# An attention and MLP kernel: every attention item, load and weight piece gets its own place in the engines' lists, k and r are transposed into the score banks, and weight pieces wait in buffers under w2

## What was changed

ORDER becomes a list in which each attention item, each load of w, k, r or v, and each weight piece (its fetch, and its split in two parts) is named at one place: FIRST holds all that comes ahead of the first gating block, and GATING, NORM, TURN and SECOND_MLP give by step what follows it. The items are finer: the scans are scan1 and scan2, apart from the transpose of w; mid makes k_mid and r_mid in one place; mask, bonus, state, ruk and middle are items too. k is transposed into score bank pair_a and r into pair_b, where both used the shared bank turn, or a bank of their own at first. Scores and bv are double. Twelve staging buffers share the place of w2, and GpSimd no longer makes low parts of weights. The first gating product waits for half of w_in only. w_in is read in natural row order and v in one transfer a tile instead of three. The x windows are two instead of three. The key-value product is made by head in 64 x 64 parts. The core of the diff:

```diff
-    WSLOTS = SEQ // G
+    WSLOTS = 2
...
         w1_hi, w1_lo = sb("w1_hi", [P, KD, F2], F32R), sb("w1_lo", [P, KD, F2], F32R)
+        with ExitStack() as before_w2:
+            lent = [before_w2.enter_context(nc.sbuf_tensor(f"lent{i}", [P, G * DM], F32))
+                    for i in range(2 * J2 // G)]
...
-        scores = sb("scores", [P, PAIRS, 2, P])
+        scores = [sb(f"scores{b}", [P, PAIRS, 2, P]) for b in range(2)]
...
-        bv = sb("bv", [P, HD])
-        v_ends = sb("v_ends", [P, PAIRS, 2, 32])
+        bv = [sb(f"bv{b}", [P, HD]) for b in range(2)]
+        v_mid = sb("v_mid", [P, PAIRS, 2, 32])
...
-                    for a in range(KD):
-                        for c in range(0, n, n // 2):
-                            heads = src[:, c:c + n // 2].rearrange("(h d) n -> h d n", d=D)
+                    for c in range(0, n, n // 2):
+                        for a in range(KD):
                             yield (hi[:, a, c:c + n // 2], lo[:, a, c:c + n // 2],
-                                   heads[4 * a:4 * a + 4, 0:32, :] if a < 2 else heads[:, 32:D, :], None)
+                                   rows_of[:, a, c:c + n // 2], None)
...
-        EARLY, MIDDLE = 8, ch1 + half + 1
-        SLOT = ([i % NST for i in range(EARLY)] + [(0, NST - 1)[i % 2] for i in range(MIDDLE - EARLY)]
-                + [1 + i % (NST - 1) for i in range(NP - MIDDLE)])
-        ON_POOL = (1, 3, 5, *range(EARLY, ch1))
+        SLOT = [*range(4, 16), 3, 0, 12, 13, 14, 15, 1, 2, 3, 1]
+        ON_POOL = ()
...
-            last = {"in": N_IN - 1, "out": N_IN + j // 2,
+            last = {"in": (N_IN // 2 if j < JF // 2 else N_IN) - 1, "out": N_IN + j // 2,
...
         def needed(g):
 
-            return G * (g + 1) + ((g + 1) % WSLOTS > 0)
+            return G * (g + 1) + ((g + 1) % (SEQ // G) > 0)
+
+
+        FIRST = [("load_w", 0), ("load_k", 0), ("load_v", 0), ("load_w", 1), ("load_k", 1), ("load_r", 1),
+                 ("load_v", 1), ("w", 0), ("k", 0), ("r", 0), ("load_w", 2), ("ruk", 0), ("load_k", 2), ("load_r", 2),
+                 ("fetch", 0), ("fetch", 1), ("fetch", 2), ("middle", 0),
+                 ("scan1", 0), ("scan2", 0), ("w", 1), ("mid", 0), ("sc", 0), ("cols", 0), ("ke", 0),
+                 ("bonus", 0), ("scan1", 1), ("mask", 0), ("kv", 0), ("k", 1), ("r", 1), ("ruk", 1), ("scan2", 1),
+                 ("y", 0), ("w", 2), ("mid", 1), ("sc", 1), ("state", 0), ("x", 0), ("load_v", 2),
+                 ("middle", 1), ("fetch", 3), ("fetch", 4), ("fetch", 5), ("fetch", 6), ("fetch", 7),
+                 ("ke", 1), ("bonus", 1), ("scan1", 2), ("mask", 1), ("k", 2), ("r", 2),
+                 ("ruk", 2), ("kv", 1), ("scan2", 2), ("y", 1), ("middle", 2), ("state", 1), ("mid", 2), ("sc", 2),
+                 ("bonus", 2), ("x", 1), ("weights", 0), ("mask", 2), ("weights", 1), ("weights", 2), ("y", 2),
+                 ("weights", 3), ("x", 2), ("weights", 4), ("weights", 5),
+                 ("fetch", 8), ("fetch", 9), ("fetch", 10), ("fetch", 11), ("fetch", 12),
+                 ("load_w", 3), ("load_k", 3), ("load_r", 3), ("load_v", 3), ("fetch", 13)]
...
+        GATING[0] = {0: [("weights", 6)], 1: [("weights", 7)], 2: [("weights", 8)],
+                     3: [("weights", 9), ("fetch", 14)], 4: [("weights", 10), ("fetch", 15)],
+                     5: [("weights", 11), ("fetch", 16)],
+                     6: [("weights", 12), ("fetch", 17)], 8: [("k", 3)], 9: [("r", 3), ("weights", 13)]}
+        NORM[0] = [("w", 3)]
+        TURN[0] = [("scan1", 3), ("fetch", 18), ("fetch", 19), ("load_w", 4), ("load_k", 4), ("load_r", 4), ("load_v", 4)]
+        SECOND_MLP[0] = {0: [("ke", 2), ("weights", 14)],
+                         1: [("scan2", 3), ("ruk", 3), ("kv", 2), ("weights", 15)],
+                         2: [("mid", 3), ("weights", 16), ("fetch", 20), ("middle", 3), ("load_w", 5)],
+                         3: [("state", 2), ("w", 4), ("weights", 17), ("fetch", 21), ("load_k", 5), ("load_r", 5)],
+                         4: [("sc", 3), ("weights", 18)],
+                         5: [("bonus", 3), ("mask", 3), ("scan1", 4), ("ke", 3)],
+                         6: [("k", 4), ("r", 4), ("kv", 3), ("weights", 19), ("scan2", 4), ("ruk", 4), ("w", 5)],
...
+                         10: [("weights", 21), ("y", 4), ("middle", 5), ("k", 5), ("r", 5), ("scan2", 5), ("ruk", 5)],
...
+        for g in range(2, GROUPS):
+            a, b, c, d = range(2 * g + 3, 2 * g + 7)
+
+            def made_of(*items):
+                return [p for p in items if p[1] < TILES and (p[0] not in ("ke", "kv", "state") or goes_on(p[1]))]
+
+            GATING[g] = {8: made_of(("y", a), ("middle", b)), 9: made_of(("k", c), ("r", c))}
+            NORM[g] = made_of(("w", c), ("x", a))
+            TURN[g] = made_of(("y", b), ("scan1", c), ("load_v", c), ("load_w", d), ("load_k", d), ("load_r", d))
+            SECOND_MLP[g] = {0: made_of(("ke", b)), 1: made_of(("x", b), ("scan2", c), ("ruk", c)),
+                             2: made_of(("kv", b), ("mid", c)), 3: made_of(("state", b), ("load_v", d), ("middle", c)),
+                             4: made_of(("sc", c)), 5: made_of(("w", d), ("bonus", c), ("mask", c)),
+                             6: made_of(("scan1", d), ("k", d), ("r", d), ("ke", c)),
+                             7: made_of(("scan2", d), ("ruk", d), ("kv", c)), 8: made_of(("mid", d), ("state", c)),
+                             10: made_of(("sc", d)), 11: made_of(("bonus", d), ("mask", d),
+                                                                 *((f"load_{p}", d + 1) for p in "wkr"))}
...
-            parts = list(attention())
-            ahead = iter(range(NP))
-
-            while parts[0] != ("x", needed(0) - 1):
-                yield (part := parts.pop(0))
-                if part in (("k", 0), ("r", 0)) or part[0] in ("sc", "y"):
...
+            yield from FIRST
...
         def turned(part, n):
-            return {"w": [(s_wz, n + 1)], "r": [(s_rm, n + 1)], "k": [(s_km, n + 1)],
-                    "ke": [(s_kte, states(n) + 1)]}[part]
+            return {"w": [(s_wz, n + 1)], "ke": [(s_kte, states(n) + 1)]}[part]
...
-            own_bank = {"w": acc[1], "r": hid[1], "ke": hid[0]}
-            return own_bank.get(item[0], turn) if item in AT_FIRST else turn
...
+            if item[0] in ("k", "r"):
+                return {"k": pair_a, "r": pair_b}[item[0]]
+            return acc[1] if item[0] == "w" and item in AT_FIRST else turn
...
+        def kv_bank(n):
+
+            return hid[1] if ("kv", n) in AT_FIRST else y_ps
...
+                if SLOT[i] in AFTER_GATING:
+                    sp.wait_ge(s_g, JF)
+                    sp.wait_ge(t_c, G)
...
+                if item[0] in ("load_w", "load_k", "load_r", "load_v"):
+                    load(item[0][-1], item[1])
+                elif item[0] == "fetch":
+                    weights(item[1])
...
-                if kind == "w":
+                if kind == "scan1":
...
+                elif kind == "scan2":
...
-                elif kind == "k":
+                elif kind == "mid":
...
-                    dve.wait_ge(s_ruk, n + 1)
-                    if n:
-                        dve.wait_ge(s_bv, 2 * n)
-                    dve.reduce_sum(bonus[:, :], by_head(ruk), AX.X).then_inc(s_bonus, 1)
-                elif kind == "r":
                     dve.wait_ge(t_r, n + 1)
...
-                elif kind == "sc":
+                elif kind == "mask":
...
+                elif kind == "bonus":
...
+                        pe.wait_ge(s_sc, 2 * n - (kind == "k"))
                     for a in range(PAIRS):
...
-                    else:
-                        pe.wait_ge(s_quiet, 2)
-                    for f in range(2):
-                        for h in range(H):
-                            q = (pair_a, pair_b)[h % 2]
-                            lo, a = 64 * (h % 2), h // 2
+                    for a in range(PAIRS):
+                        for f, e in ((0, 0), (0, 1), (1, 0), (1, 1)):
...
-                        last = pe.matmul(y_ps[0:ROW1, a * 2 * D:(a + 1) * 2 * D], kt_mid[:, a, 0:ROW1],
-                                         v_in[b][:, a * 2 * D:(a + 1) * 2 * D], start=True, stop=True)
+                        for e in range(2):
+                            of = slice((2 * a + e) * D, (2 * a + e + 1) * D)
+                            last = pe.matmul(kv_bank(n)[64 * e:64 * e + 64, of], kt_mid[:, a, 64 * e:64 * e + 64],
+                                             v_in[b][:, of], start=True, stop=True)
```

More of the change, by code:

```diff
@@ L127, in rwkv_mlp_kernel @@
         stage = [x2[:, :, :].rearrange("p a n -> p (a n)"), cg[:, 0:PIECE], h_all[:, 0:PIECE],
-                 sb("raw", [P, PIECE])[:, :]]
-        by_rstd = [stage[-1][:, e * DM:(e + 1) * DM] for e in range(G)]
+                 sb("raw", [P, PIECE])[:, :], *(t[:, :] for t in lent)]
+        RAW, AFTER_GATING = 3, (1, 2)
```

(131 more changed lines are left out.)

121 lines of the change are left out of this document (46 added, 75 removed).

## The computation

```python
def _attn_ref(r, k, v, w, u):              # B, H, S, D = 2, 8, 768, 48
    for t in range(S):
        kt, vt, rt, wt = (k[:, :, t], v[:, :, t], r[:, :, t], w[:, :, t])
        cur = np.einsum('bhd,bhe->bhde', u[None] * kt, vt)
        y[:, :, t] = np.einsum('bhd,bhde->bhe', rt, state + cur)
        state = wt[:, :, :, None] * state + np.einsum('bhd,bhe->bhde', kt, vt)
# x = y as (2, 768, 384)
# gating block, d_ff = 1024: h = relu(x @ w_in); conv = 3-tap convolution of h along the sequence
#   x = (h * sigmoid(conv)) @ w_out
# second MLP, width 1536: out = x + relu(normalised(x) * g_ln @ w_ch1) @ w_ch2
```

## Baseline

| | before |
|---|---|
| time, median of 3 | 433.77 us (432.04 to 434.29) |
| the profiled execution, its own time | 434.07 us |
| its span, first to last instruction | 432.3 us |
| TensorE busy | 373.3 us (86%) |
| VectorE busy | 243.1 us (56%) |
| ScalarE busy | 148.4 us (34%) |
| GpSimd busy | 87.3 us (20%) |
| mean granted TensorE clock | 0.944 of full speed |
| moved by DMA | 20.42 MB |

### Profiler output for the unedited kernel

The page is one execution under the profiler, slowest core; times in us unless marked ns, Lnnn a source line. Parts: engine busy times, 40 slices in busy tenths (PEclk is TensorE's granted clock), DMA queues, the critical chain, the costliest instruction groups (busy, mean ns, idle before and its releaser), DMA issues.

```text
span 432.3 us, 8651 instructions
## 1 busy us (share of the span) xinstructions
PE 373.3 (86%) x3255; PEld 352.0 (81%) x3255; DVE 243.1 (56%) x498; ACT 148.4 (34%) x359; POOL 87.3 (20%) x150
## 2 busy tenths in 40 slices
PE   6669796779998499999789999699989699995995
PEld 5558695779998498999689998599988599994994
DVE  4565697795367773368763188862287721385120
ACT  1213384252256221256311256311256211463111
POOL 5344212240220411141032050032050000010001
PEclk9669989698999889999999999989999989998799
DMA  8489131556010133001321010301000000010001
GB/s 140 111 167 199 45 111 55 127 138 152 8 38 1 38 55 58 0 20 36 56 57 20 2 36 20 57 0 22 0 27 12 2 2 2 0 39 0 2 0 36
DMA packets 62786, 20.42 MB, mean 47 GB/s; under 512 B 56959, under 2 KB 61210, under 8 KB 62746
## 3 DMA queue, kind: packets, MB, share of 16 engines
q1 hardware_dynamic: 61520, 19.47, 20.5%
q10 hardware_dynamic: 1226, 0.41, 0.5%
HBM read 17.51 MB, written 2.36 MB: 46 GB/s over the span
## 4 chain that ended last, share of the span: by engine, by line
PE 46%; DVE 8%; ACT 4%; issue 3%; POOL 0%; POOLq 0%; DVEq 0%; ACTq 0%
PE hid L392 7%; PE acc L392 7%; PE hid L393 6%; PE hid L394 6%; PE acc L394 6%; PE acc L393 6%; ACT g_hi L638 2%; PE turn L1002 1%; DVE suf L826 1%; PE y_ps L1047 1%; PE y_ps L1055 1%; DVE g_lo L794 1%; DVE stats L927 1%; PE y_ps L1064 1%; PE pair_a L1020 1%
## 5 line engine op out<-in xcount | busy, mean ns | idle before, releaser
L951 DVE SCALAR_TENSOR_TENSOR g_lo<-hid,g_hi 128x256 fp32r<-128x256 f32 x72 | 30.3, 421 | 112.2 <-ACT g_hi L752 112.1
L752 ACT ACTIVATE g_hi<-hid 128x256 fp32r<-128x256 f32 x72 | 27.7, 385 | 157.2 <-PE acc L394 135.1
L392 PE MATMUL hid<-xc_hi,w_hi 128*128 128x256 f32 x216 | 66.7, 309 | 6.6 <-DVE xc_lo L941 4.9
L393 PE MATMUL hid<-xc_lo,w_hi 128*128 128x256 f32 x216 | 63.1, 292 | 0.0
L394 PE MATMUL hid<-xc_hi,w_lo 128*128 128x256 f32 x216 | 63.0, 292 | 0.0
L773 DVE SCALAR_TENSOR_TENSOR cg<-h_all,cols,cg 128x256 f32<-128x256 f32 x96 | 50.5, 526 | 6.0 <-ACT cg L706 5.4
L392 PEld LDWEIGHTS hid<-xc_hi,w_hi 128*128 128x128 f32 x216 | 43.0, 199 | 10.1 <-issue 6.1
L392 PE MATMUL acc<-w_hi,g_hi 128*128 128x384 f32 x144 | 49.0, 340 | 0.0
L394 PE MATMUL acc<-w_hi,g_lo 128*128 128x384 f32 x144 | 49.0, 340 | 0.0
L393 PE MATMUL acc<-w_lo,g_hi 128*128 128x384 f32 x144 | 48.7, 338 | 0.0
L392 PE MATMUL acc<-wout_hi,g_hi 128*128 128x384 f32 x96 | 35.1, 365 | 11.3 <-DVE g_lo L794 6.3
(11 more groups left out here) (143 smaller groups left out, 775.5 us busy)
## 6 DMA issues: line engine op xcount, KB each, us to landing
w_dec<-in_w SPq DMA_DIRECT2D x12, 192.0 KB, 3.8
k_in<-in_k SPq DMA_DIRECT2D x12, 192.0 KB, 4.3
out<-x SPq DMA_DIRECT2D x12, 192.0 KB, 1.9
r_in<-in_r SPq DMA_DIRECT2D x11, 192.0 KB, 4.0
raw<-in_moe_w_ch SPq DMA_DIRECT2D x4, 384.0 KB
v_in<-in_v SPq DMA_DIRECT2D x12, 96.0 KB, 2.7
cg<-in_moe_w_ch SPq DMA_DIRECT2D x3, 384.0 KB
h_all<-in_moe_w_ch SPq DMA_DIRECT2D x3, 384.0 KB
```

What stands on the lines that cost most here:

```text
L392: pe.matmul(out_ps, lh, rh, start=start and i == 0, stop=False)
L393: pe.matmul(out_ps, lh, rl, start=False, stop=False)
L752: act.activation(a_hi[j % 2][:, :], hid[j % 2][:, 0:GP], ACT.Relu)\
L951: dve.scalar_tensor_tensor(out=a_lo[j % 2][:, :], in0=hid[j % 2][:, 0:GP], scalar=0.0, in1=a_hi[j % 2][:, :].bitcast(F32), op0=ALU.max, op ...
```

## On the chip

Change in run time: -6.6%.

The changed kernel takes 404.74 us (404.38 to 406.16) against 433.75 us; the ratio is 0.934, with a 95% interval of 0.931 to 0.938. That is 29 us less. It lies inside the predicted range, 5.3 us under the predicted 410 us. The profiled execution took 404.38 us, its span 402.6 us.

What follows compares the result with a forecast made beforehand. The prediction took TensorE, busy 86% of the span, to bound the kernel, with its idle time and slow start to win. Its terms, 5 + 8 + 8 + 2 + 1 = 24 us off, gave 410 us, between 396 and 424.

Steps and rivals of the forecast that it cites:

- The start, 5 us off: Head, 48 us before the first gating matmul: asking for only half of the first weight and moving casts should save 5 us.
- The first gating block, 8 us, through the borrowed buffers: First gating block, 37 us: weight pieces arriving in twelve borrowed buffers instead of queueing behind four should save 8 us.
- The waits for k_mid, 15.5 us, of which 8 come off: Later groups: TensorE's seven waits for the shared transpose bank, 15.5 us; k and r in score banks should save 8 us.
- The stretch from 140 to 160 us, 2 us off: From 140 to 160 us, TensorE idle 6.1 us at a clock of 0.83: should fare better by about 2 us.
- Smaller key-value products, 1 us: Attention's key-value products: making them smaller should save perhaps 1 us.
- What was to stay: Waits for g_lo, 6.3 us, and the MLPs of the two last groups: no gain counted.
- The way to the slower side: fixed places in VectorE's list delay each group: Attention ahead of gating steps delays each group a microsecond and starves the first, about 440 us; chance of slower 0.06.

## Afterwards

### Why the prediction was right, and where its account was off

The change made the kernel 29 us faster, 404.74 against 433.75 us. The main cause is that VectorE's long attention work no longer stands between TensorE and what it needs next: scans, k_mid and r_mid, masks and state are dealt out in small parts over the steps of the second MLP, each one or more steps ahead of the product that uses it. With everything else of the change kept, but the later attention dealt out in whole items as before, the kernel took 416.7 us, 12.0 us more, the largest single step. Only a third of that shows as waiting: in the span TensorE was idle 4.1 us more and busy 8.2 us more for the same number of instructions, at a mean granted clock of 0.963 against 0.986. The other steps have been measured too. With k and r transposed into the score banks as the only change, the old kernel took 426.2 us (7.6 us less). With four staging buffers instead of sixteen the new one took 411.2 us (6.4 us more). The old kernel with a reordered start, half of w_in waited for and the two banks took 423.2 us, and 6.5 us more lie between it and the 416.7 us. They stand for all that the two still differ in (above all finer parts at the start, sixteen buffers, one transfer for v, key-value products by head), which was not taken apart. Every step depends on what else is in the kernel: the 6.4 us of the buffers are measured in the finished kernel, and are not to be added to the others.

The forecast of 24 us lay near the 29 in part by luck. It took the idle time of two stretches (7.0 us from 60 to 80, 6.1 us from 140 to 160) and, apart from them, the seven waits for k_mid, the part that VectorE makes from the transposed k: 15.5 us. But two of those seven waits, 5.2 and 5.8 us, are the idle time of these stretches, so 11.0 us were counted twice. Against that stand a start forecast too small by 6.1 us and a part forecast to stay that did not.

Point by point:

- *The start, 5 us off.* The direction was right and the term was mis-sized: the first gating product came 11.1 us earlier, at 37.0 us. The prediction saw fewer transfers and casts in the way. It said nothing of TensorE's order: in the old list the third tile's w stood ahead of the first tile's key-value product and y on TensorE, and waited 4.0 us for its load, so that the first x came at 32.2 us; now it comes at 19.8 us. With the loads reordered and half of w_in waited for, four buffers and the old items, the block started at 43.1 us; with the new list and four buffers at 38.6, with sixteen at 37.0. Such starts are not exact to 1 us: the changed list with sixteen buffers began the block at 37.0 us in two kernels and at 38.4 in a third, where the clock fell at 25 us. The mean clock of the start rose from 0.86 to 1.00, which is a part of the 11.1 us.
- *The first gating block, 8 us, through the borrowed buffers.* The size came out (7.4 us) and the reason did not, so the match is luck. With four buffers the block took 30.6 us, with sixteen 28.4, a difference of 2.2 us, and the clock in those two executions was 0.94 and 1.00. With sixteen buffers and the old dealing it took 35.5 us, as long as before (35.8). The time had gone at its end, where four scans stood ahead of the normalisation on VectorE and TensorE waited 6.1 us; in the kernel before, 5.2 of the 7.0 us idle from 60 to 80 us were the wait for k_mid behind the same scans, and none of TensorE's waits in that stretch was for a weight piece. With the banks alone changed, TensorE waited 3.7 us there for the centred x, and the block took 33.6 us. This is the step that failed: the stretch was put down to staging without asking what ended its longest wait.
- *The waits for k_mid, 15.5 us, of which 8 come off.* Right in size and in reason: 7.6 us with the banks alone, and 7.4 us when added to another start. Of the rest, 8.2 us came back as the wait for the centred x, 11.6 instead of 3.4 us, as the prediction had said of a later wait.
- *The stretch from 140 to 160 us, 2 us off.* Its idle time was one more wait for k_mid, 5.8 of 6.1 us. The clock was 0.83 there and is 1.00 now. Over the span the mean granted clock rose from 0.944 to 0.986 and TensorE's busy time fell from 373.3 to 354.6 us with more instructions. The stall comes first, and the clock falls behind it. In the kernel before (columns: length, busy of TensorE, its weight loads, VectorE, ScalarE, GpSimd with counts, granted clock, DMA share, GB/s):

```profile
60.00:68.00 8.00, 6.96 (x49) 6.67 (x48) 7.80 (x16) 6.36 (x15) 0.00 (x0) 1.00 0.35 112
68.00:76.00 8.00, 4.55 (x29) 3.76 (x27) 5.22 (x12) 3.11 (x7) 2.53 (x4) 1.00 0.13 25
76.00:84.00 8.00, 5.48 (x51) 5.27 (x51) 5.75 (x13) 1.72 (x3) 2.00 (x4) 0.57 0.49 117
```

  TensorE was busy 4.6 of the 8 us from 68 to 76. From 74 to 78 it did nothing, the clock was 0.83 from 76 to 77 and 0.50 right behind, and the 8 us from 76 ran at a mean of 0.57, mostly at the lower level, 1.2 GHz: the four transposes of r took 1.09 us there, and those of w just before the stall 0.63. With the items dealt out as before in the changed kernel it is the same, 4.2 us busy of 11 and then 5 us at 0.50. In the changed kernel itself TensorE is busy 5.1 of the 9 us at that place, which is the same share as 4.6 of 8, but its longest wait there is 1.8 us and not 5.2, and the clock stays at 1.00. The Trainium skill, "TensorE: Matmul & The Clock Gate", section "What's actually happening", says that the clock depends on how busy the engine has been recently; these traces agree. The list alone does not settle it, though: at 25 us of the same list the clock fell in one kernel (0.63 from 24 to 28 us) and stayed at 1.00 in two. No run changes the clock by itself, so what each step owes to the clock and what to waiting is known only as the split of TensorE's span into busy and idle.
- *Smaller key-value products, 1 us.* Not tried by itself; it is part of the 6.5 us.
- *What was to stay.* The waits for g_lo, the low part of the gate's result, fell from 6.3 to 2.6 us; with the old dealing they were 6.1. From the last but one second MLP to the end the kernel takes 83.0 us instead of 87.5, since less attention is left for it (486 TensorE instructions instead of 548). The prediction put both at nothing.
- *The way to the slower side: fixed places in VectorE's list delay each group.* This did not happen, but the mechanism is real. When the same VectorE work, with the score products that need it, was moved as one lump from ahead of the normalisation to behind it, the kernel took 432.6 us, 15.9 us more than with the old dealing: the score products then waited 20.8 us in all for r_mid, the part that VectorE makes from the transposed r.

### What to carry to other kernels

Where a serial chain on one engine feeds a busy TensorE, cut the chain into parts with TensorE work between them, and put the consumer a step or more behind its producer. The runs here show the two together; which of them counts more was not tried. Moving the whole chain ahead of or behind the urgent item only moves the wait: here 6.1 us at one place against 2.8 and 5.5 at two. A private bank for each transposed operand makes room for that distance, and by itself gave a quarter of the gain (7.6 of 29 us). Before an idle stretch is put down to loads, look at what ended its longest wait, and count each wait once. And look at the granted clock behind a pause: with the old dealing two thirds of the added time was TensorE doing the same work more slowly.

### What was not expected of the hardware

The same scan (L842) took 0.67 us on VectorE in the median of its twelve executions in the changed kernel, and 1.43 us beside a wide GpSimd instruction. VectorE:

```profile
6.63 0.70 DVE L837 TENSOR_TENSOR_SCAN suf<-wz,opens 128x261 f32<-128x261 f32 x1 [4.05 <-ACT wz L678]
7.25 1.43 DVE L842 TENSOR_TENSOR_SCAN pre<-wz,opens 128x260 f32<-128x260 f32 x1
```

and GpSimd in the same microseconds:

```profile
7.10 1.03 POOL L538 TENSOR_TENSOR ruk<-r_in,u_all 128x384 f32<-128x384 f32 x1 [2.93 <-DMA k_in<-in_k]
8.20 1.27 POOL L541 TENSOR_TENSOR ruk<-ruk,k_in 128x384 f32<-128x384 f32 x1
```

The Trainium skill, "SBUF — State Buffer", section "Who interferes with whom", says that a VectorE instruction with two inputs in SBUF contends with a GpSimd instruction that reads SBUF. The scan has two such inputs, and the trace agrees. So GpSimd's help can cost more than its own time. What giving up its low parts of the weights is worth by itself was not tried.
